# The first copy of the block means on VectorE, with tile 0 normalised between the two sets of maxima of tile 2

## What was changed

VectorE makes the first copy of the means (value buffer 0) straight from the bank `TX`, ahead of tile 2's first set of maxima. The second set of tile 2 moves behind the normalisation of tile 0. ScalarE makes only the copy for buffer 1 and waits for VectorE's; that copy already stood behind tile 1's two exponentials, which no longer have the first copy ahead of them. The counts in the waits follow.

```diff
@@ weigh_values (TensorE)
-                    pe.wait_ge(means_act, min(T + 1, 2) if T < TPB else 4)
+                    if T == 0:
+                        pe.wait_ge(means_dve, 1)
+                    else:
+                        pe.wait_ge(means_act, 1 if T < TPB else 3)
                     if 2 <= T < TPB:
-                        pe.wait_ge(means_dve, 1)
+                        pe.wait_ge(means_dve, 2)
@@ transpose_x (TensorE)
-                    pe.wait_ge(means_act, 2)
+                    pe.wait_ge(means_act, 1)
@@ ScalarE's list
             copy_q(2)
-            act.wait_ge(means_mm, 1)
-            means(vw_early[:, 0], TX).then_inc(means_act, 1)
...
                 if T == 1:
+                    act.wait_ge(means_dve, 1)
                     means(vw_early[:, 1], TX).then_inc(means_act, 1)
@@ VectorE
+            def first_means():
+                dve.wait_ge(means_mm, 1)
+                nc.vector.tensor_scalar(vw_early[WIN:KEYS, 0, :, :, 0:D],
+                                        TX[WIN:KEYS, :].rearrange("p (h d) -> p h d", h=H).unsqueeze(1)
+                                        .to_broadcast([NBLK, 2, H, D]), 1.0 / BLOCK, None,
+                                        ALU.mult).then_inc(means_dve, 1)
+
             def repeat_means():
-                dve.wait_ge(means_act, 1)
+                dve.wait_ge(means_dve, 1)
@@ VectorE's list
                 if T == 1:
+                    first_means()
                     shift(2, 0)
-                    shift(2, 1)
...
                 if T == 1:
+                    shift(2, 1)
                     repeat_means()
```

## The computation

```python
k_sum = k.reshape(B, H, nb, block, D).max(axis=3)
v_sum = v.reshape(B, H, nb, block, D).mean(axis=3)
...
a = np.exp(scores_all)
a = a / (np.sum(a, axis=-1, keepdims=True) + 1e-09)
v_all = np.concatenate([v, v_sum], axis=2)
return np.matmul(a, v_all).astype(np.float32)
...
xn = x / rms * rms_g
return (silu * val @ w_out).astype(np.float32)
...
h = x @ w_in
g = h - np.tanh(h)
return (g @ w_out).astype(np.float32)
```

## The kernel as it stood

| | |
|---|---|
| three runs | 616.6, 617.09, 617.79 us; median 617.09 |
| profiled execution | 617.76 us; span in the trace 615.8 us |
| mean granted TensorE clock | 0.999 of full speed |
| busy share of the span | PE 99%, PEld 93%, DVE 68%, ACT 52%, POOL 28% |
| PE on the chain that ended last | 96% of the span |
| PE busy from 20 to 25 us, from 25 to 30 us, from 35 to 40 us | 4.78, 4.76, 4.10 of 5 us each |

### Profiler output for the unedited kernel

One profiled execution on the slowest core, in us unless ns is written; L12 is line 12 of the kernel. 1 busy time (PEld: TensorE's weight loads), 2 busy tenths in 40 slices (PEclk: granted clock), 3 DMA queues, 4 the chain that ended last, 5 costly groups with the idle time before them and its releaser, 6 DMA issues.

```text
span 615.8 us, 10870 instructions
## 1 busy us (share of the span) xinstructions
PE 607.5 (99%) x3990; PEld 569.7 (93%) x3990; DVE 419.4 (68%) x845; ACT 321.8 (52%) x621; POOL 173.0 (28%) x222
## 2 busy tenths in 40 slices
PE   7999999999999999999999999999999999999997
PEld 7779999999999998999999899999999989999996
DVE  3797866665633669887776689998544587666642
ACT  5685464534434436655555577676333376555542
POOL 4764511210110322222220935560200222222200
PEclk9999999999999999999999999999999999999999
DMA  8999921342211303222221522224123032222102
GB/s 247 190 251 200 211 61 36 94 96 49 74 53 52 94 17 86 70 70 69 68 69 34 172 70 69 75 63 140 33 77 95 2 100 71 69 69 69 34 2 103
DMA packets 96188, 53.92 MB, mean 88 GB/s; under 512 B 33736, under 2 KB 90312, under 8 KB 95944
## 3 DMA queue, kind: packets, MB, share of 16 engines
q1 hardware_dynamic: 95704, 52.44, 32.6%
q10 hardware_dynamic: 432, 0.79, 0.3%
HBM read 50.07 MB, written 3.15 MB: 86 GB/s over the span
## 4 chain that ended last, share of the span: by engine, by line
PE 96%; DMA 1%; DVE 1%; issue 1%; ACT 0%; POOL 0%; SPq 0%; DVEq 0%
PE bank L958 11%; PE bank L962 11%; PE bank L960 11%; PE bank L881 11%; PE bank L883 11%; PE bank L882 11%; PE bank L1066 7%; PE bank L1067 7%; PE bank L1065 7%; PE bank L865 2%; PE bank L813 1%; PE bank L843 1%; PE bank L749 1%; DMA k_rows<-in_k_dram 1%; PE bank L877 1%
## 5 line engine op out<-in xcount | busy, mean ns | idle before, releaser
L1788 DVE TENSOR_TENSOR h_lo<-pd,h_hi 128x384 fp32r<-128x384 f32 x112 | 68.7, 614 | 21.6 <-ACT h_hi L1327 12.7
L1067 PE MATMUL bank<-y_hi,h_lo 128*128 128x512 f32 x192 | 75.4, 393 | 0.0
L1066 PE MATMUL bank<-y_lo,h_hi 128*128 128x512 f32 x192 | 75.3, 392 | 0.0
L1065 PE MATMUL bank<-y_hi,h_hi 128*128 128x512 f32 x192 | 74.8, 390 | 0.0
L702 POOL TENSOR_TENSOR ws_raw<-x_raw 128x256 f32<-128x256 f32 x16 | 12.9, 806 | 200.6 <-DMA x_raw<-in_moe_w_in_dram 95.8
L881 PE MATMUL bank<-h_hi,z_hi 128*128 128x384 f32 x192 | 64.5, 336 | 0.0
L882 PE MATMUL bank<-h_lo,z_hi 128*128 128x384 f32 x192 | 64.2, 334 | 0.0
L883 PE MATMUL bank<-h_hi,z_lo 128*128 128x384 f32 x192 | 64.2, 334 | 0.0
L1327 ACT CAST h_hi<-pd 128x384 fp32r<-128x384 f32 x48 | 24.8, 516 | 50.0 <-DVE pd L1818 38.2
L2003 DVE TENSOR_TENSOR total<-part,bank 128x384 f32<-128x384 f32 x48 | 26.3, 551 | 33.2 <-PE bank L962 24.7
L1473 ACT CAST h_hi<-pd 128x384 fp32r<-128x384 f32 x64 | 32.6, 513 | 20.9 <-DVE pd L2012 20.7
(11 more groups left out here) (221 smaller groups left out, 1704.7 us busy)
## 6 DMA issues: line engine op xcount, KB each, us to landing
x_raw<-in_moe_w_in_dram SPq DMA_DIRECT2D x32, 256.0 KB, 3.4
y_raw<-in_moe_w_out_dram SPq DMA_DIRECT2D x32, 256.0 KB, 2.8
x_raw<-in_moe_w_gate_dram SPq DMA_DIRECT2D x24, 256.0 KB, 3.1
y_raw<-in_moe_w_val_dram SPq DMA_DIRECT2D x24, 256.0 KB, 3.3
z_raw<-in_moe_w_out_dram SPq DMA_DIRECT2D x16, 384.0 KB, 3.4
k_rows<-in_k_dram SPq DMA_DIRECT2D x8, 384.0 KB, 6.5
qn<-in_q_dram SPq DMA_DIRECT2D x12, 256.0 KB, 7.1
vw_early<-in_v_dram SPq DMA_DIRECT2D x12, 192.0 KB, 5.2
```

Of the source, the lines that this page charges most:

```text
L1065: nc.tensor.matmul(AB[t][:], a_hi, w_hi, start=begins, stop=False, skip_group_check=True)
L1066: nc.tensor.matmul(AB[t][:], a_hi, w_lo, start=False, stop=False, skip_group_check=True)
L1067: last = nc.tensor.matmul(AB[t][:], a_lo, w_hi, start=False, stop=ends, skip_group_check=True)
L1788: nc.vector.tensor_tensor(dst, full, high.bitcast(f32), ALU.subtract).then_inc(done, 1)
```

## Measured

The kernel needs nearly the same time, 0.17% more.

| | before | changed |
|---|---|---|
| median of 22 runs each | 616.90 us | 617.90 us |
| lowest to highest | 616.25 to 617.79 us | 617.09 to 619.42 us |
| ratio, 95% interval | | 1.0017 (1.0011 to 1.0023) |
| profiled execution, span | 617.76, 615.8 us | 617.43, 615.3 us |
| scaling of tile 0 starts, after the start of tile 1's scores | 11.83 us | 12.50 us |

What follows compares the result with a forecast made beforehand. VectorE's chain was taken to bound the head, with TensorE nearly gapless behind. Tile 1's values come 0.35 to 0.45 us earlier, part is given back, 0.2 to 0.4 us remains: 616.8 us, range 615.8 to 617.7.

Steps and rivals of the forecast that it cites:

- What bounds the head: Between 22 and 31 us the chain runs over VectorE; TensorE behind has nearly no gaps, so gains move the rest forward.
- The first copy on VectorE: In VectorE's idle stretch: 1.1 us, ending about 24.4; tile 0's values start as before or 0.1 us later.
- The gain from the early normalisation: In the head: tile 0's normalising starts about 25.6, not 26.0 us; tile 1's values begin 0.35 to 0.45 us earlier.
- ScalarE's copies of the probabilities: In the head, for tile 1: 1.07 us from 26.46 before; they can start near 26.1 us.
- The step that failed: On GpSimd: tile 2's second subtraction, half of 1.93 us, ends near 28.6; scaling starts about 29.4, not 29.60 us.
- The other side: Head: late second set holds back GpSimd, exponentials, tile 3's scores; 0.6 us delay, 617.7 us; slower by over 0.2%: 0.08.

## Looking back

### Why the prediction was wrong

Times after "the mark" are counted from the start of tile 1's scores, 17.77 us in the trace of before and 16.55 in the changed one.

**Main cause.** The change is slower by 1.0 us (0.7 to 1.4), and the traces account for 0.7 of it. The second set of tile 2's maxima, moved behind the normalisation of tile 0, lets GpSimd's second subtraction start so late that it falls beside VectorE's copy of the means and takes 1.49 us, where its twin takes 0.99. The root mean square of tile 0 stands behind it on GpSimd, VectorE waits 0.63 us for that before it can scale tile 0, and the scaling starts 0.67 us later after the mark. With the two sets put back together, and all else of the change kept, the kernel took 617.22 us (616.92 for the kernel before beside it) and the loss at the scaling was 0.05 us. With the order alone changed in the kernel before it took 617.46, with 0.46 us lost there; the other 0.21 is VectorE's first copy of the means, which took 1.23 us where ScalarE took 1.02 and so made the late subtraction later still. When ScalarE made the other copy, the one from buffer to buffer, in place of VectorE, the subtraction took 0.99 us and 0.49 of the 0.67 us were gone (617.35 us). The medians of these three lie too close together to be told apart; the traces carry the attribution.

**What bounds the head: right in part.** The forecast was that VectorE and TensorE pace the head and that all behind moves with it. In the changed kernel GpSimd paced it for one stretch, and the rest did move with it: the loss of 0.67 us at the scaling is still 0.69 at the MLP's first matmuls, 12 us later, and 0.72 at the end of the span (598.75 against 598.03 us after the mark). These figures lie at the lower end of the measured 0.7 to 1.4 us; whether the rest of the median's 1.0 us is chance of the runs or something else was not settled.

**The first copy on VectorE: mis-sized a little.** It was put at 1.1 us and took 1.23, so tile 0's values start 6.86 us after the mark and not 6.65, 0.2 us late where "as before, or 0.1 us later" was said.

**The gain from the early normalisation: too large.** Tile 1's values were to begin 0.35 to 0.45 us earlier; counted from the mark they began 0.10 us earlier (9.40 against 9.50). The normalisation of tile 0 started 0.18 us earlier (8.05 against 8.23) where 0.4 was forecast, and the late start of tile 0's values, above, is the difference. Tile 1's values were released by ScalarE's copies of the probabilities and no longer by xn; the forecast had these copies about 0.35 us earlier, and they came 0.05 earlier (8.64 against 8.69), after 0.87 us of waiting for TensorE's transpositions, which stand behind tile 0's late values. VectorE then came to the division of tile 1 straight from the second set and its copy, without the 0.61 us of idle time it had before, and was ready for the scaling 11.87 us after the mark, against 11.82 before. So by these traces the scaling would have gained nothing even with GpSimd in time, where 0.2 us was forecast.

**The step that failed.** It is the time put for GpSimd's second subtraction of tile 2: about 1 us in the forecast, 1.49 in the changed kernel. The prediction let the second subtraction end near 28.6 us by taking half of 1.93 us for it, and the scaling start at 29.4 in place of 29.60. On the clock of before, which is 1.22 us behind the changed kernel's (17.77 against 16.55 at the mark), the subtraction started at 27.84, ended at 29.33, and the scaling started at 30.27. Of the 0.87 us by which the scaling was missed 0.49 is the stretch (1.49 where 1.0 was put); 0.24 is the later start, and 0.14 the small steps behind, which took 0.94 us to the scaling's start and not 0.8. The duration was taken from a stretch where VectorE's copy lay beside GpSimd's subtractions for the last 0.12 us only (from 27.16 to 27.28 us), while the change itself moves the subtraction onto that copy: both follow the second set of maxima, one on each engine.

**The other side: named, and not chosen.** The prediction's strongest way to a slower time was that the late second set holds back GpSimd, for 617.7 us. That is what happened, except for what was held up. ScalarE did wait, 0.28 us, for the late subtraction before its second exponential of tile 2, but it cost nothing: TensorE's transpositions of these began 11.96 us after the mark, against 12.06 before, and the scores of tile 3 began 10.49 us after it, against 10.58. What cost time was the wait of the scaling. The result, 0.17% slower, still lies within the 0.2% to which the prediction gave 0.79; that says nothing for its mechanism, which had the sign the other way.

### What to carry to other kernels

When an operation is moved, price the neighbours that it gets in time, not only its own slot: here GpSimd's subtraction, priced at half of 1.93 us from one stretch, took 1.49 where VectorE copied from SBUF to SBUF beside it. An instruction that releases another engine should not be moved back to fill a wait before following that engine's list to its next result; here GpSimd's slack of 1.45 us was eaten by a second subtraction that ended 2.05 us later after the mark (11.56 against 9.51): about 1.5 us of later start and 0.5 of stretch. And for changes of under 1 us compare traces from a mark that the change can't reach: the start alone varied by 1.2 us.

### What the runs showed of the hardware

GpSimd's subtraction of 128x480 elements took 0.99 us as the median of the 24 in the kernel before, and 1.48 to 1.49 beside VectorE's copy of 24x1024 from SBUF to SBUF (0.69 us), in all three kernels in which it started 0.05 us behind that copy; in the kernel with ScalarE's copy in its place it took 0.99. VectorE's own copy kept its 0.69 us. In the kernel before and in the changed one the two subtractions of tile 0, from 16.79 us in the former, took 2.38 us together, beside VectorE's three additions of 128x512 elements with both operands in SBUF (3.19 us from 17.43). The Trainium skill, page "SBUF — State Buffer", section "Who interferes with whom", says that VectorE's copies can use a pair of ports that GpSimd shares, and that whichever starts first holds it for its whole instruction while the other stands still. The traces agree in who loses; the 0.50 us are a little less than the 0.64 that the copy still had to run. The other way round they show no loss: in the kernel before and in the one with the two sets together the copy began while a subtraction had 0.12 and 0.13 us to go, and took its 0.69 us.

VectorE took 1.23 us to scale 24x1024 elements out of PSUM and 0.69 to copy as many from SBUF to SBUF. The Trainium skill, page "VectorE: DVE Perf Modes", section "Why PSUM operands drop a tier", has it that fp32 from PSUM stays at the plain rate; the two durations agree with that. A pair of subtractions lying beside VectorE's maxima and division, which read the banks in PSUM, was not stretched: 1.93 us for two, from 30.91 us in the changed kernel.
